# Products with 64 weight columns on the two halves of the partitions, in a fused linear attention and two MLPs

### What is the reference?

```python
# 4 batches, 8 heads, 768 tokens, heads of 48 elements
f = 1.0 / (1.0 + np.exp(-f_logit))
for t in range(S):
    state = f[:, :, t, :, None] * state + np.einsum('bhd,bhe->bhde', k[:, :, t], v[:, :, t])
    y[:, :, t] = np.einsum('bhd,bhde->bhe', q[:, :, t], state)
x = np.ascontiguousarray(y.transpose(0, 2, 1, 3)).reshape(B * S, H * D)      # 3072 x 384
xn = x / np.sqrt(np.mean(x * x, axis=-1, keepdims=True) + 1e-06) * rms_g
g = xn @ w_gate                                                              # 384 -> 1536
x = (g * sigmoid(g) * (xn @ w_val)) @ w_out                                  # 1536 -> 384
h = np.maximum(x @ w_in, 0.0)                                                # 384 -> 2048
return (h * h) @ w_out2                                                      # 2048 -> 384
```

### What does the change do?

In `outputs`, each product with 128 weight columns becomes two with 64 columns, one for each half of the tokens; the results go to partitions 0 to 63 and 64 to 127 of the same bank. In `new_state`, a product for a pair of heads (128 weight columns, 96 moving columns) becomes one for each head (64 weight columns, 48 moving columns), so that only the diagonal blocks of a pair are made; `add_state` moves the two blocks in two operations, and the state is cleared once at the start. Two keep-clock products are put behind the first unit's outputs.

```diff
             def outputs(u):
                 for h in range(H):
                     if u >= B and h % 2 == 0:
                         p = h // 2
-                        nc.tensor.matmul(p_y[:, bass.ts(p, 2 * D)], qg[:, bass.ts(p, P)], state[:, b, p, :],
-                                         start=(p == 0), stop=False, skip_group_check=True)
-                    mm = nc.tensor.matmul(p_y[:, bass.ts(h, D)], masked(u)[:, bass.ts(h, P)], v[:, h, :],
-                                          start=(u < B and h == 0), stop=(h == H - 1), skip_group_check=True)
+                        for half in range(2):
+                            nc.tensor.matmul(p_y[bass.ts(half, DP), bass.ts(p, 2 * D)], qg[:, bass.ts(2 * p + half, DP)],
+                                             state[:, b, p, :], start=(p == 0), stop=False, skip_group_check=True)
+                    for half in range(2):
+                        mm = nc.tensor.matmul(p_y[bass.ts(half, DP), bass.ts(h, D)],
+                                              masked(u)[:, bass.ts(2 * h + half, DP)], v[:, h, :],
+                                              start=(u < B and h == 0), stop=(h == H - 1), skip_group_check=True)
                 mm.then_inc(y_made, 1)
             def new_state(u):
-                for p in range(PAIRS):
-                    mm = nc.tensor.matmul(p_kv[:, bass.ts(p, 2 * D)], kgn[:, bass.ts(p, P)],
-                                          v[:, 2 * p:2 * p + 2, :].rearrange("p h d -> p (h d)"), start=True, stop=True)
+                for h in range(H):
+                    mm = nc.tensor.matmul(p_kv[bass.ts(h % 2, DP), bass.ts(h, D)], kgn[:, bass.ts(h, DP)], v[:, h, :],
+                                          start=True, stop=True)
                 mm.then_inc(kv_made, 1)
             ...
             outputs(0)
+            keep_clock(2)
             scores(1)
             ...
             def add_state(u):
                 dve.wait_ge(kv_made, u + 1)
-                kv, st = (banks[bank_set(u)[1]][:, 0:DM].rearrange("p (a n) -> p a n", a=PAIRS),
-                          state[:, u % B, :, :])
-                if u < B:
-                    nc.vector.tensor_copy(st, kv).then_inc(kv_added, 1)
-                else:
-                    dve.wait_ge(state_decayed, u - B + 1)
-                    nc.vector.tensor_tensor(st, kv, st, ALU.add).then_inc(kv_added, 1)
+                dve.wait_ge(state_cleared, 1)
+                for half in range(2):
+                    rows, n = bass.ts(half, DP), bass.ts(half, D)
+                    kv, st = (banks[bank_set(u)[1]][rows, 0:DM].rearrange("p (a n) -> p a n", a=PAIRS)[:, :, n],
+                              state[rows, u % B, :, n])
+                    if u < B:
+                        nc.vector.tensor_copy(st, kv).then_inc(kv_added, 1)
+                    else:
+                        dve.wait_ge(state_decayed, u - B + 1)
+                        nc.vector.tensor_tensor(st, kv, st, ALU.add).then_inc(kv_added, 1)
             ...
+            nc.gpsimd.memset(state[:], 0.0).then_inc(state_cleared, 1)
```

More of the change, by code:

```diff
@@ L141, in fused @@
         k_turned, kgn_copied = sem("k_turned"), sem("kgn_copied")
-        y_made, kv_made, kv_added = sem("y_made"), sem("kv_made"), sem("kv_added")
+        y_made, kv_made, kv_added, state_cleared = sem("y_made"), sem("kv_made"), sem("kv_added"), sem("state_cleared")
         end_made, endd_made, min_made, state_decayed = (sem("end_made"), sem("endd_made"), sem("min_made"),
@@ L323, in scores @@
                     if has_state(before):
-                        pe.wait_ge(kv_added, before + 1)
+                        pe.wait_ge(kv_added, 2 * before + 2)
                     else:
@@ L402, in down @@
                 if n == 0:
-                    pe.wait_ge(kv_added, 2)
+                    pe.wait_ge(kv_added, 4)
                     pe.wait_ge(x_scaled, parts(LEAD))
@@ L846, in decay_state @@
                 pool.wait_ge(endd_made, u - B + 1)
-                pool.wait_ge(kv_added, u - B + 1)
+                pool.wait_ge(kv_added, 2 * (u - B) + 2)
                 st = state[:, u % B, :, :].rearrange("p a (s n) -> p a s n", s=2)
```

### Where does the old version spend its time?

How to read it: one execution, slowest core, us unless ns; L and a number is a source line. 1 busy time by engine, 2 the same in 40 slices (tenths; PEclk the granted TensorE clock), 3 DMA queues, 4 the chain that set the end, 5 groups by cost and what they waited for, 6 DMA issues and landing times.

```text
span 990.3 us, 12619 instructions
## 1 busy us (share of the span) xinstructions
PE 976.8 (99%) x5156; PEld 826.9 (83%) x5156; DVE 396.2 (40%) x583; ACT 362.3 (37%) x633; POOL 168.5 (17%) x192
## 2 busy tenths in 40 slices
PE   8899999999999999999999999999999999999996
PEld 8899888888888888888888888888888888888885
DVE  5965433443343343433422224434334333343332
ACT  5646333333333433333323344333233333333322
POOL 1147302211212112111101443001001010010000
PEclk9999999999999999999999999999999999999999
DMA  8841303210321121120003331010010010200101
GB/s 288 284 125 52 94 8 97 80 60 15 111 59 51 46 89 51 51 83 2 1 1 112 95 112 64 1 64 1 14 51 1 33 32 1 64 1 0 33 1 35
DMA packets 34704, 58.47 MB, mean 59 GB/s; under 512 B 2640, under 2 KB 23888, under 8 KB 34640
## 3 DMA queue, kind: packets, MB, share of 16 engines
q1 hardware_dynamic: 34208, 57.47, 18.5%
q10 hardware_dynamic: 432, 0.13, 0.1%
HBM read 48.15 MB, written 9.44 MB: 58 GB/s over the span
## 4 chain that ended last, share of the span: by engine, by line
PE 96%; DVE 2%; issue 1%; ACT 0%; POOL 0%; DVEq 0%; POOLq 0%
PE bank L395 29%; PE bank L427 20%; PE bank L491 20%; PE bank L409 15%; PE bank L353 4%; PE bank L329 2%; PE bank L351 2%; PE bank L361 2%; PE bank L339 1%; PE bank L314 1%; PE bank L374 1%; DVE fqk L672 0%; DVE fqk L678 0%; DVE wts L734 0%; DVE fqk L657 0%
## 5 line engine op out<-in xcount | busy, mean ns | idle before, releaser
L395 PE MATMUL bank<-xp,wts 128*128 128x512 f32 (+1 forms) x1404 | 315.6, 376 | 0.5 <-DVE xp L718 0.5
L395 PEld LDWEIGHTS bank<-xp,wts 128*128 128x128 f32 x1404 | 247.5, 188 | 45.8 <-issue 0.7
L491 PE MATMUL bank<-xp,wts 128*128 128x512 f32 x864 | 211.4, 389 | 0.0
L427 PE MATMUL bank<-hp,wts 128*128 128x512 f32 x864 | 211.1, 389 | 0.0
L559 ACT CAST hp<-hp_raw 128x512 fp32r<-128x512 f32 (+1 forms) x174 | 105.8, 608 | 245.8 <-DVE hp_raw L805 158.2
L491 PEld LDWEIGHTS bank<-xp,wts 128*128 128x128 f32 x864 | 162.2, 188 | 33.6
L427 PEld LDWEIGHTS bank<-hp,wts 128*128 128x128 f32 x864 | 162.2, 188 | 33.6
L409 PE MATMUL bank<-hp,wts 128*128 128x512 f32 (+1 forms) x702 | 163.3, 377 | 0.0
L740 DVE TENSOR_TENSOR hp<-hp_raw,hp 128x512 fp32r<-128x512 f32 (+1 forms) x174 | 119.6, 687 | 93.2 <-ACT hp L559 93.1
L823 DVE TENSOR_TENSOR hp_raw<-act_out 128x512 f32<-128x512 f32 x96 | 80.9, 843 | 178.3 <-ACT act_out L639 178.3
L805 DVE TENSOR_TENSOR hp_raw<-bank,act_out 128x512 f32<-128x512 f32 (+1 forms) x78 | 50.7, 650 | 242.0 <-PE bank L395 240.2
(11 more groups left out here) (72 smaller groups left out, 579.8 us busy)
## 6 DMA issues: line engine op xcount, KB each, us to landing
fqk<-in_qkf SPq DMA_DIRECT2D x24, 512.0 KB, 5.3
wts_raw<-in_w SPq DMA_DIRECT2D x12, 576.0 KB, 8.2
fqk<-in_qkf SPq DMA_DIRECT2D x24, 258.0 KB, 4.1
fqk<-in_qkf SPq DMA_DIRECT2D x24, 256.0 KB, 2.5
wts_raw<-in_w SPq DMA_DIRECT2D x16, 384.0 KB, 3.4
vn<-in_vt SPq DMA_DIRECT2D x24, 192.0 KB, 5.3
x2d<-x2s SPq DMA_DIRECT2D x6, 768.0 KB, 4.5
xp_raw<-x2d SPq DMA_DIRECT2D x6, 768.0 KB, 4.4
```

The costliest lines, as they stand in the source:

```text
L395: mm = nc.tensor.matmul(banks[bank][:, 0:tokens.size], wts[:, slot, wpart, bass.ts(t, P)], xp[c % 2][:, xpart, t, tokens], start=(i == 0), ...
L427: mm = nc.tensor.matmul(banks[ACC2[t]][:], wts[:, 2 * j + 1, wpart, bass.ts(t, P)], hp[(N1 + m) % HS][:, hpart, :], start=(j == 0 and i == 0),
L491: mm = nc.tensor.matmul(banks[UP2[m % 4]][:], wts[:, 2 * j, wpart, bass.ts(t, P)], xp[g % 2][:, xpart, t, :], start=(i == 0), stop=(i == 3 ...
```

### How long did it take before?

| quantity | value |
|---|---|
| time, median of 3 runs | 991.74 us (990.32 to 992.19) |
| the profiled execution's own time | 991.97 us |
| its span in the profile | 990.3 us |
| TensorE matmul busy (PE) | 976.8 us (99%) |
| TensorE weight load busy (PEld) | 826.9 us (83%) |
| VectorE (DVE) | 396.2 us (40%) |
| ScalarE (ACT) | 362.3 us (37%) |
| GpSimd (POOL) | 168.5 us (17%) |
| granted clock of TensorE, mean | 0.996 |

### What was predicted before the run?

TensorE was taken to bound the kernel. Its products save 22 us and some 4 us are taken back, so 991.7 - 18 = 974 us, with a range of 962 to 996 us.

### Faster or slower?

Run time went down by 2.3%.

The changed kernel takes 968.19 us (median, 967.76 to 968.80) against 991.89 us beside it: a ratio of 0.9765, with a 95% interval from 0.9748 to 0.9782. It is 23.7 us faster. The profiled execution took 968.55 us, its span is 966.8 us, and the mean granted clock is 0.996 as before.

A forecast was written before the change was run, and what follows sets the result against it.

The forecast's parts named there:

- the mechanism: In TensorE's order: products on different halves of the array overlap, as the alternating scores do, so 1,408 instructions cost 55 us.
- TensorE bounds the kernel, so its time goes to the end: Whole kernel: the chain that ended last is 96% TensorE's own work, so time saved there reaches the end almost in full.
- The 128 weight columns set the old interval of 110 ns, not the stream: Old outputs and state products: 110 ns each with 96 moving columns, nearly the same with 48, so weight columns likelier set it.
- Without overlap 64 columns cost 55 ns and nothing is gained: The 1,408 new instructions: if the interval halves and nothing overlaps, 55 ns each, no gain.
- With overlap 35 ns, and 39 ns with a fixed cost of so short an instruction: The 1,408 new instructions: 35 ns with overlap, taken as 39 ns, together 55 us, 22 us less than before.
- 0.63 of 55 ns: New instructions: the scores' 69 ns is 0.63 of the full interval; that factor on 55 ns gives 35 ns.
- The allowance: New instructions: a fixed cost of so short an instruction, raising the forecast interval from 35 to 39 ns.
- Some 4 us are given back: Entering and leaving the split array 24 times, two keep-clock products and mask waits in the first 60 us: some 4 us.
- the 22 us forecast: Outputs and state products: 1,408 new instructions take 55 us, 22 us less than before.
- The floor of 69 ns, the way to a slower kernel: Doubled instructions stay near the scores' 69 ns: 97 us, 20 us more, time 1,012 us; chance of slower by over 0.2%: 0.17.
- State copies and clearing are off the path: The two state copies on VectorE and the clearing on GpSimd: off the path.

### Why was the prediction right, and which term was off?

The direction, the mechanism and the range held: 974 us were forecast, 962 to 996, and 968.19 us were measured. The sizes in the sum were partly luck. The main cause is shown: two halves of the array's columns work at the same time when neighbours in the order use different halves. In a unit with all its products, outputs and state update took 3.49 us for 32 instructions of 128 weight columns and take 2.19 us for 64 of 64 columns; with the same 64 put half after half they took 3.70 us, and the kernel 998.22 us, slower than without the change. Twelve instructions that alternate take 0.40 us, as long as six on one half.

The prediction's steps, one by one:

- *TensorE bounds the kernel, so its time goes to the end.* Right from the fifth unit on: its scores started 0.63 us earlier (58.20 for 58.83 us) and TensorE's last matmuls 22.9 us earlier (953.65 for 976.59 us), so 22.3 us were gained between, where each of 16 units saves some 1.19 us (3.49 less 2.19, the MLP products around taking 0.11 us longer) and each of the last four, without a state update, some 0.75 us (2.59 us from 495.80 to 498.39 before, 1.73 us from 473.70 to 475.43 after, less the same 0.11 us). That makes 22.0 us. The remaining 0.6 us of the 23.5 us by which the span is shorter lie behind those last matmuls.
- *The 128 weight columns set the old interval of 110 ns, not the stream.* Supported: in the fourth unit of the kernel before, 16 instructions with 48 moving columns took 1.72 us (46.01 to 47.73), 108 ns each, and eight with 96 took 0.88 us, 110 ns each. In the changed kernel, too, 24 moving columns in place of 48 left the time at 968.13 us.
- *Without overlap 64 columns cost 55 ns and nothing is gained.* Right in kind, too low in size: without alternation the instructions came every 58 ns on average, every 67 ns inside one half of the outputs of a full unit, and the kernel became 0.7% slower than before.
- *With overlap 35 ns, and 39 ns with a fixed cost of so short an instruction.* The 35 ns were hit, but by two errors that cancel: 0.63 of 55 ns was the sum, and half of 67 ns is what the runs showed, since alternating halves overlapped in full. That the factor was taken from the scores, whose weights also have 64 rows in place of 128, was a loose likeness; no run shows what makes them cheaper. The allowance was then the mis-sized term: full units showed 34 ns and not 39. Summed by units (16 of 2.19 us, four of 1.73 us, and four early ones of 1.54 us) the 1,408 instructions take 48 us and not 55, 29 us less than the 77 us of before.
- *Some 4 us are given back.* It was more: the first four units save about 1.06 us each in these two stages (the fourth took 2.60 us before and 1.54 us after), an estimated 4.2 us together, and only 0.63 us of it was left by the fifth unit's scores; waits of TensorE rose from 6.0 to 8.1 us, and two keep-clock products were added. Entering and leaving the split array cost 0.11 us in a full unit, 2.6 us if all 24 pay it. That is some 6 us. This error and that of the allowance partly cancel: the products gave 7 us more than the 22 us forecast, and 2 us more were given back.
- *The floor of 69 ns, the way to a slower kernel.* It did not bind: the new instructions come every 34 ns. The worry was near to what one half shows by itself, 67 ns; the alternation is what kept it away.
- *State copies and clearing are off the path.* Right from the fifth unit on, and for the clearing, which takes 1.38 us at the very start. In the first 60 us it was wrong: there the copies, two of 0.35 us in place of one of 0.55 us, hold 2.3 us of the chain that ended last, in place of 0.5 us before. Later the two additions take 0.35 us each in place of one of 0.56 us, and no wait of TensorE names them.

The Trainium skill, in "TensorEngine Tiling (Array Packing)", section "Key Properties", says that tiles load weights and multiply in parallel, and that changing the tiling mode drains the engine. The case agrees with both: 34 ns against 58 ns by the order alone, and 0.09 us more on entry, where the weight loads of the state products stood idle 6.6 us over the 20 units, against 1.5 us in the kernel before. Its "Theoretical Speedup" of up to 2x came out as 1.6x here against the whole array (3.49 to 2.19 us), and as 2x against one half by itself (12 instructions in place of six in 0.40 us).

The parts of the change do not add up. With the outputs alone put on the two halves the kernel went from 990.08 to 974.20 us, with the state update alone it stayed at 991.44 us, and both together gave 968.19 us (beside 991.89 us). Behind outputs that already use the split array, the state update saves 0.45 us a unit; behind outputs on the whole array it saves 0.14 us, because it then pays for entering itself, and in the profiled execution with the state update alone the early units lost 2.1 us, about as much as the 16 units behind them gained.

### What carries over to other kernels?

Where small products follow each other at an interval that their weight columns set, two products of half the columns on the two halves of the array can beat one, but only if the halves alternate in the order: half after half gave it all back here. Put all products that use the split array side by side, so that entering and leaving is paid once. Look for the saving where the engine never waits; in a stretch where it waits for others, shorter products become longer waits.

### What did the runs show of the hardware that was not expected?

The order of the same 64 instructions changed their interval from 34 to 58 ns, and the kernel by 30 us. On different halves the overlap was complete: 0.40 us for six instructions on one half, 0.40 us for twelve on both. A product on the second half even started ahead of products on the first half that stand before it in the order (147.07 against 147.11 us, with the halves one after the other). Halving the moving columns of over half of the new instructions changed nothing (968.13 against 968.19 us).
